# Reordering VectorE's, GpSimd's and the load queue's work inside the slots of a fused attention and MLP kernel

### What is the reference?

```python
scores = scale * q @ k.T                    # per batch and head, 576 x 576
scores = where(masks, scores, -1e9)         # window 32, plain or with dilation 4
attn = exp(scores - max); attn /= sum(attn) + 1e-9
x = (attn @ v), heads side by side          # 2304 x 512
h = x @ w_in;  g = maximum(0.01 * h, h)     # 2304 x 2048
x1 = g @ w_out                              # 2304 x 512
c = (x1 @ w1) * (x1 @ w2)                   # 2304 x 1024
out = (c @ w3) @ w_out2                     # w3 @ w_out2 is formed first (w_c)
```

### What does the change do?

On VectorE, the cast of a weight block moves to the head of the slot. Ahead of it, in the slots of h and x1 only, comes the normalisation of the group whose scores were in the slot before. In the slots of a, b and y ("crowded") the normalisation stays late in the slot, and where a slot has one, the cast follows it. On GpSimd the weight block goes first, and the low parts of k and q come behind it but four slots ahead of their scores instead of three. ScalarE's rounding of q and k and the loads of q and k move a slot sooner too.

```diff
             def load_slots():
                 for n in range(B * SLOTS):
-                    for b, g in groups_at(0, n):
-                        load_qk(b, g)
-                        load_v(b, g)
+                    for group in groups_at(0, n + 1):
+                        load_qk(*group)
+                    for group in groups_at(0, n):
+                        load_v(*group)
...
             for n in range(B * SLOTS):          # GpSimd
-                for group in groups_at(0, n + 3):
+                if n + LEAD < B * SLOTS:
+                    low_ring(n + LEAD + 1, (n + LEAD) % RING, (n + LEAD) % RAW)
+                for group in groups_at(0, n + 4):
                     low_k(*group)
                     low_q(*group)
                 for group in groups_at(0, n - 2):
                     low_v(*group)
-                if n + LEAD < B * SLOTS:
-                    low_ring(n + LEAD + 1, (n + LEAD) % RING, (n + LEAD) % RAW)
...
             for n in range(B * SLOTS + 2):      # VectorE
                 b, stage, i = ended_at(n - 1) or (None, None, None)
                 b2, stage2, i2 = ended_at(n - 2) or (None, None, None)
+                crowded = n % SLOTS >= SLOT_AB
+                normalised = groups_at(0, n - 1)
+                if not crowded:
+                    for group in normalised:
+                        normalise(*group)
+                if n + LEAD < B * SLOTS and not (crowded and normalised):
+                    high_ring(n + LEAD)
                 if stage == "x1":
                     low_x1(b, i)
...
                     mask_and_max(*group)
                 for group in groups_at(1, n):
                     low_pt(*group)
-                if n + LEAD < B * SLOTS:
-                    high_ring(n + LEAD)
                 for group in groups_at(2, n):
                     low_x(*group)
-                for group in groups_at(0, n - 1):
-                    normalise(*group)
+                if crowded:
+                    for group in normalised:
+                        normalise(*group)
+                if n + LEAD < B * SLOTS and crowded and normalised:
+                    high_ring(n + LEAD)
                 if stage2 == "h":
                     low_g(b2, i2)
...
                 for group in groups_at(0, n):   # ScalarE
                     exp(*group)
-                for group in groups_at(0, n + 3):
+                for group in groups_at(0, n + 4):
                     high_qk(*group)
```

### What does the profiler show before the change?

The page is one execution under the profiler, slowest core; times in us unless marked ns, Lnnn a source line. Parts: engine busy times, 40 slices in busy tenths (PEclk is TensorE's granted clock), DMA queues, the critical chain, the costliest instruction groups (busy, mean ns, idle before and its releaser), DMA issues.

```text
span 844.4 us, 12098 instructions
## 1 busy us (share of the span) xinstructions
PE 827.8 (98%) x4160; PEld 677.6 (80%) x4160; DVE 538.5 (64%) x964; ACT 349.5 (41%) x969; POOL 480.3 (57%) x384
## 2 busy tenths in 40 slices
PE   7999999999999999999999999999999999999998
PEld 3555887888888878888888788888888888888887
DVE  2888578768963687788735877798378831145620
ACT  3785445455632454456424444555244400022211
POOL 5654666767764658777746777777433443233310
PEclk9999999999999999999999999999999999999999
DMA  9872653554343444445344444543522222212001
GB/s 235 245 205 83 200 151 105 151 151 133 102 138 113 141 127 129 139 136 139 109 127 125 128 135 138 151 128 100 150 63 63 63 71 68 63 50 76 1 19 57
DMA packets 59004, 99.36 MB, mean 118 GB/s; under 512 B 8768, under 2 KB 19008, under 8 KB 58944
## 3 DMA queue, kind: packets, MB, share of 16 engines
q1 hardware_dynamic: 54528, 93.87, 40.1%
q10 hardware_dynamic: 4416, 4.72, 1.6%
HBM read 91.75 MB, written 6.82 MB: 117 GB/s over the span
## 4 chain that ended last, share of the span: by engine, by line
PE 84%; DVE 9%; ACT 3%; issue 2%; POOL 1%; DMA 1%; SPq 0%; ACTq 0%; DVEq 0%; POOLq 0%
PE unit_ps L886 64%; PE score_ps L909 5%; PE unit_ps L848 3%; PE o_ps L835 3%; PE o_ps L909 2%; PE turn_ps L909 2%; PE score_ps L814 2%; ACT probs L645 2%; PE turn_ps L822 2%; DVE probs L482 1%; DVE stats L485 1%; DVE probs L479 1%; DVE probs L494 1%; DVE stats L490 1%; ACT qk_hi L624 1%
## 5 line engine op out<-in xcount | busy, mean ns | idle before, releaser
L397 POOL TENSOR_TENSOR w_lo<-w_raw,w_hi 128x512 fp32r<-128x512 f32 x224 | 322.9, 1452 | 213.1 <-DVE w_hi L465 201.9
L886 PE MATMUL unit_ps<-x_hi,w_hi 128*128 128x512 f32 x512 | 200.9, 392 | 0.0
L886 PE MATMUL unit_ps<-x_lo,w_hi 128*128 128x512 f32 x512 | 200.2, 391 | 0.0
L886 PE MATMUL unit_ps<-x_hi,w_lo 128*128 128x512 f32 x512 | 199.4, 389 | 0.0
L886 PE MATMUL unit_ps<-g_hi,w_hi 128*128 128x512 f32 x384 | 151.5, 395 | 0.0
L886 PE MATMUL unit_ps<-g_lo,w_hi 128*128 128x512 f32 x384 | 150.5, 392 | 0.0
L886 PE MATMUL unit_ps<-g_hi,w_lo 128*128 128x512 f32 x384 | 149.6, 390 | 0.0
L465 DVE CAST w_hi<-w_raw 128x512 fp32r<-128x512 f32 x218 | 115.2, 542 | 36.7 <-PE unit_ps L886 14.0
L415 POOL TENSOR_TENSOR qk_hi<-qk_raw,qk_hi 128x448 fp32r<-128x448 f32 x48 | 60.3, 1257 | 111.0 <-ACT qk_hi L624 111.0
L886 PEld LDWEIGHTS unit_ps<-x_hi,w_lo 128*128 128x128 f32 x512 | 96.2, 188 | 20.7
L886 PEld LDWEIGHTS unit_ps<-x_hi,w_hi 128*128 128x128 f32 x512 | 96.3, 188 | 18.5 <-issue 0.2
(11 more groups left out here) (105 smaller groups left out, 1234.2 us busy)
## 6 DMA issues: line engine op xcount, KB each, us to landing
w_raw<-w SPq DMA_DIRECT2D x80, 256.0 KB, 2.8
qk_raw<-attn_qk SPq DMA_DIRECT2D x96, 208.0 KB, 4.0
w_raw<-w_in SPq DMA_DIRECT2D x64, 256.0 KB, 2.7
w_raw<-w_out SPq DMA_DIRECT2D x64, 256.0 KB, 2.6
w_raw<-w_c SPq DMA_DIRECT2D x32, 256.0 KB, 2.6
v_raw<-attn_v SPq DMA_DIRECT2D x48, 128.0 KB, 3.7
out_t<-tmp ACTq DMA_DIRECT2D x16, 256.0 KB, 3.1
m_raw<-w_last SPq DMA_DIRECT2D x8, 256.0 KB, 8.0
```

What stands on the lines that cost most here:

```text
L397: pool.tensor_tensor(w_lo[:, slot, :], w_raw[:, raw_slot, :], w_hi[:, slot, :].bitcast(F32), ALU.subtract).then_inc(w_lo_made, 1)
L886: last = pe.matmul(unit_ps[u % BANKS][:], w[:, s % RING, cols], m[:, k0 + k, 0:MAIN], start=first and k == 0 and n == 0, stop=final and k ...
```

### How fast was the old version?

| what | value |
|---|---|
| median of 3 runs | 847.1 us (846.91 to 847.64) |
| profiled execution, its time | 846.32 us |
| its span | 844.4 us |
| TensorE matmul (PE) busy | 827.8 us, 98% |
| VectorE (DVE) busy | 538.5 us, 64% |
| ScalarE (ACT) busy | 349.5 us, 41% |
| GpSimd (POOL) busy | 480.3 us, 57% |
| granted TensorE clock | full in all 40 slices |

### What was expected?

TensorE, busy for 98% of the span, was taken to bound the kernel. Waits of 7.6 + 1.2 = 8.8 us at most, of which 7 us were taken off, gave 840.1 us, range 838.0 to 844.0.

### Did it help?

Faster: a run takes 0.77% less time than it did.

With the change the kernel takes 840.82 us (median of 6 runs, 839.89 to 841.14); the kernel before took 847.0 us beside it. The ratio is 0.9923, with a 95% interval of 0.9913 to 0.9934: 6.2 us less.

The account below looks back on a forecast made before the run.

Parts of the forecast that it names:

- the 8.8 us: TensorE's weight-load waits in the three attention batches: 7.6 us for normalised probabilities plus 1.2 us for q's low parts, at most.
- the normalisation coming first: End of h: normalisation starts near 302.5 and ends near 305.4, before TensorE wants it about 305.6; waits of 7.6 us go.
- q and k 0.4 us a batch: q and k a slot sooner have about 2.7 us more, against 0.4 us of waiting.
- this stretch: End of h: exponentials done at 302.47, normalisation begun at 304.71 behind leaky step and cast, product ended 307.57; TensorE waited 2.00 us.
- the two kinds of wait: TensorE's weight loads waiting 7.6 us in six turns for normalised probabilities and 1.2 us in three for q's low parts.
- a small new wait or two: On TensorE: new waits that may come and, with overlap with draining matmuls, reduce the gain to 7 us.
- The danger that it named: Slots of a and b: late low weights, about 0.3 us for each of 36 groups; with h's gain lost, about 858 us.

### Why was the prediction right, and where its reasons were not?

**The main cause.** The kernel became 6.2 us faster because TensorE stands still less in the three batches that carry attention. One batch took 173.94 us and takes 171.66 us, 6.84 us in three. The listed waits of TensorE's weight loads there were 7.6 us for the normalised probabilities and 1.2 us for the low part of q, at the end of h and in x1, and 1.0 us for the low part of c at the start of y; what is left is a single new wait of 2.2 us in all. No arithmetic changed. The prediction said that TensorE bounds the kernel, that these waits are all that can be won, and that some 7 of 8.8 us would be. That held, but the 8.8 us was not "at most" what there was to win: it left out the 1.0 us for the low part of c, which is gone too.

**What removes the waits.** The prediction put nearly all of the gain down to the normalisation coming first and gave q and k 0.4 us a batch. As an account of the finished change that step doesn't hold. The normalisation first does what was said of it: alone it removes every wait for the probabilities, and the kernel took 842.39 us (4.9 us less). But q and k sooner alone gave 843.56 us (3.7 us less, three times the 1.2 us allowed for them); both together, with the casts in their old place, 839.75 us. And with the normalisation left late but the other two parts in place the kernel took 839.81 us, with no wait at all in the three batches. So the normalisation first is one of two ways to the same end, and the finished change gains nothing by it: 839.81 us without it, 840.82 us with it, intervals of the ratios overlapping (0.9896 to 0.9926 and 0.9913 to 0.9934). The traces, one of each kernel, even give it a small cost, 171.07 us a batch without it and 171.66 us with it.

**Why there are two ways.** The first transposition beside x1 (the turning of a group's probabilities for the product with v) wants its probabilities some 3 us behind the end of the exponentials. In the kernel before they were ready after 5.10 us: 0.79 us of ScalarE's rounding of q and k stood ahead of the scaling that the leaky step (the maximum of 0.01 h and h) waits for, then came the leaky step and a cast, then an add of 0.99 us and a product of 1.62 us, both beside GpSimd. The normalisation first jumps the queue and is over after 1.13 us. q and k sooner takes out the 0.79 us and lets the add run in 0.16 us: 3.45 us, a wait of 0.36 us left. With the cast moved ahead of the leaky step as well, GpSimd is done with its block before the normalisation begins, the product takes 0.69 us, and it is over after 2.20 us. The prediction reckoned this stretch by VectorE's order alone and missed that ScalarE's and GpSimd's orders set the same length.

**Waits are not a sum.** The prediction added the two kinds of wait and took a share off. Taken singly they don't add up: with the normalisation first alone, TensorE came sooner to the third group's scores and waited there 0.91 to 1.24 us for the low part of q, where it had waited 0.4 us. Three deadlines lie within some 11 us (first transposition, first product with v, third scores), each fed by the same VectorE and GpSimd; what is won at one was in part spent at the next. The change itself spends a part in this way: TensorE waits 0.74 us a batch for the low part of the probabilities. With the normalisation left late that wait is absent, though VectorE stood still about as long there (1.26 us against 1.12). The timelines differ in the casts: left late, a cast was done before VectorE stood still, and the next took 0.41 us; with the normalisation first the same cast came behind, and the next took 1.52 us beside GpSimd's block. That this makes the wait is read from the two timelines and was not tried by itself. The prediction allowed for "a small new wait or two", and that term had the right size.

**The danger that it named.** It feared that in the slots of a and b casts behind the normalisation would make the low weights late, and reckoned about 858 us for it. In the change TensorE is busy there for 40.00 of 40 us, as before. But the casts at the head of the slot alone made the kernel 12.7 us slower (859.98 us), and with the normalisation first 9.4 us slower (856.64 us). The place was in part the one feared: with the casts alone TensorE was busy for 37.83 of 40 us in the slots of a and b, and some 3.0 of 7.3 us of waiting a batch lay there. What came late was q's low part, and in a smaller share the probabilities', not the weights. The rest lay at the end of h and in x1. There GpSimd, in its old order, stood 5.47 us at k waiting for ScalarE while cast blocks lay ready, and caught up just when VectorE had its own work to do, at 1.35 us instead of 0.69 for the product and 1.51 instead of 0.42 us for a cast. Beside GpSimd's new order and the sooner q and k the same casts cost nothing that can be told apart from zero (839.75 us without, 840.82 us with). The part on q and k is thus the one that the change can least do without: taking it out costs 15.8 us, and taking out either of the other two costs nothing. The prediction gave that part 0.4 us a batch and no share in keeping the casts harmless, so that the casts cost nothing is luck as far as its reasons go. Which piece of the part does it, the loads, ScalarE's rounding or GpSimd's order, was not separated.

**The size.** 7 us were forecast, 6.2 us measured. In the two traces the three batches gave 6.84 us and the whole span 5.2 us, since some 1.6 us were lost in the first stage, which the change doesn't touch. That stage ended between 85.33 and 87.89 us in the eight traces; what makes it vary is not settled, and it is why differences of 1 us between the times of two of these kernels are not explained further.

That VectorE's instructions are longer because GpSimd works beside them is read from when they coincide in six traces; no run took GpSimd's work away and kept the rest.

### What carries over to other kernels?

Where a busy engine waits only briefly and only at a few places, list the deadlines that follow each other closely and, for each, the whole way from the last common event through every engine, with the order in which each engine takes its work; the fix that one engine's order suggests may have a twin on another engine. The parts of a reordering are best tried in all combinations: here the part that looked like the cause was needless in the end, and a part that cost 12.7 us alone was harmless beside its partner. Where two engines slow each other down, ask of every move which of their instructions will now run at the same time.

### What did the runs show of the hardware?

In these traces VectorE's instructions fall in two kinds beside GpSimd. The product of the normalisation (two inputs from SBUF) took 0.69 us with GpSimd idle and 1.60 to 1.62 us beside it; a cast 0.41 and 1.36 to 1.52 us. The maximum, with one input from SBUF, had a mean of 682 ns in the kernels before and after alike, and the leaky step, which reads PSUM and SBUF, 690 and 688 ns. In the run with q and k sooner alone, the slow product ended 0.55 us behind the end of GpSimd's block (307.15 and 306.60 us), which is near the 0.69 us that it takes undisturbed, as if it had stood until then.

The Trainium skill, "SBUF — State Buffer", section "Who interferes with whom", states that VectorE instructions with two SBUF inputs contend with GpSimd instructions that read SBUF, that casts in a two-port mode contend with GpSimd, that a reduction doesn't, and that the one that issues first keeps the shared port pair while the other blocks. The product, the maximum and the blocked product above agree with it; which mode the casts ran in no run shows. The order of issue can't be read from the records. In the run with the normalisation first and q and k sooner, GpSimd's low part of q is listed from 307.94 us, and VectorE's cast of 308.01 us still took 0.41 us while GpSimd's instruction took 1.96 us instead of 1.01 (the median of its kind in that run); there the one listed second was not held. Starts on GpSimd are rough in these records, so this doesn't settle the rule.
